# A fused attention and two-MLP kernel: P is transposed in the array's two halves, and the last key blocks and first moves of q come at other places

### Which function is being tuned?

```python
# q, k, v: (4, 8, 576, 64) float32; tau = 0.02
scores = matmul(q, k.transpose(0, 1, 3, 2)) / sqrt(64)
thresh = max(scores, axis=-1, keepdims=True) - tau
scores = where(scores >= thresh, scores, -1e9)
attn = exp(scores - max(scores, axis=-1, keepdims=True))
attn = attn / (sum(attn, axis=-1, keepdims=True) + 1e-9)
x = matmul(attn, v).transpose(0, 2, 1, 3).reshape(2304, 512)
h = x @ w_in                       # (512, 2048)
g = where(h >= 1, h, where(h <= -1, 0, (h + 1) ** 2 / 4))
x = g @ w_out                      # (2048, 512)
h = x @ w2_in
out = (h - tanh(h)) @ w2_out
```

### What does the change do?

P of a tile was transposed by four full-array transposes into one bank, with one bank for each of the two tiles of a step. Now each block of 128 x 128 is transposed as two of 64 rows, one in each half of the array's rows, and the halves write to two banks; both tiles share the two banks. ScalarE copies them with a view that puts the halves together, and waits for both tiles of a step. The last key blocks of a step's pair of tiles are transposed a step later, ahead of `turn_main`, in one visit with the turns of q and k; for some pairs the first turn of q and k is a step earlier. At the start, the small moves of the last queries of pair 0 are issued behind the loads of pair 2, with a semaphore of their own.

```diff
--- before.py
+++ after.py
@@ -182,6 +182,7 @@
         pool_passed = sem("pool_passed")
 
         first_moved = sem("first_moved")
+        first_last_moved = sem("first_last_moved")
 
         block = ctx.enter_context(nc.Block())
 
@@ -257,7 +258,9 @@
 
             if p == 1:
                 return [(0, 0)] * 4
-            return [(TPP * p - p % 2 - 14 + 2 * y, 0) for y in range(4)]
+
+            first = 16 if p % 2 == 0 and p > 2 else 14
+            return [(TPP * p - p % 2 - (first, 12, 10, 8)[y], 0) for y in range(4)]
 
 
 
@@ -315,6 +318,15 @@
                 return pt_first[:, 4 * head:4 * head + 4, r * P:(r + 1) * P]
             slots = pt_second[:, 0:8 * G2].rearrange("p (s c) -> p s c", c=G2)
             return slots[:, 4 * head:4 * head + 4, (r - 2) * P:(r - 1) * P]
+
+        def pt_bank(t):
+
+
+            return ps_pt[:, :, 4 * D * (t % 2):4 * D * (t % 2 + 1)]
+
+        def last_blocks(b, t0):
+
+            return [t for t in (t0 - 6, t0 - 5) if t % TPP in (1, 3, 5, 7, 8) and tile_lives(b, t)]
 
         def pt_rem(t):
             r = (t % TPP) // 2
@@ -371,6 +383,9 @@
                              near[native(0), first:S].bitcast(F32)).then_inc(moved, 16)
                 sp.dma_start(far[other(1), first:4 * P].bitcast(F32),
                              near[native(1), first:4 * P].bitcast(F32)).then_inc(moved, 16)
+
+            def last_queries(p, half, moved):
+                near, far = q_near(p, half), q_far(p, half)
                 for to, rows in ((far, other(1)), (near, native(1))):
                     sp.dma_start(to[rows, LAST_ONCE_MORE].bitcast(F32),
                                  near[native(1), LAST].bitcast(F32)).then_inc(moved, 16)
@@ -384,6 +399,10 @@
                     sp.wait_ge((first_hi_done, first_lo_done)[half], 4)
                     far_queries(0, half, DIRECT_TILES // 2 * P, first_moved)
 
+            def move_first_last():
+                for half in range(2):
+                    last_queries(0, half, first_last_moved)
+
             def move_k(p):
                 for half, part in ((0, K_HI_PART), (1, K_LO_PART)):
                     sp.wait_ge(split_done, NSPLIT * (p - 1) + part)
@@ -393,6 +412,7 @@
                 for half, part in ((0, Q_HI_PART), (1, Q_LO_PART)):
                     sp.wait_ge(split_done, NSPLIT * (p - 1) + part)
                     far_queries(p, half, 0, q_moved)
+                    last_queries(p, half, q_moved)
 
             def load_chunk(m):
 
@@ -418,6 +438,7 @@
             load_qk(1)
             move_first()
             load_qk(2)
+            move_first_last()
             move_k(1)
             move_q(1)
             load_v(0)
@@ -608,22 +629,22 @@
                     act.wait_ge(o_ready, group)
 
             def copy_main(b, t):
-                act.wait_ge(main_turned, TPB * b + t + 1)
+
+                act.wait_ge(main_turned, TPB * b + t - t % 2 + 2)
                 pt_free(b, t)
-                bank = ps_pt[:, t % 2, :]
+                bank = pt_bank(t).rearrange("p h (k c) -> p h k c", c=D)
                 if t % TPP < 8:
-                    nc.scalar.activation(pt_main(t), bank.rearrange("p (k c) -> p k c", c=P),
+                    nc.scalar.activation(pt_main(t).rearrange("p k (h c) -> p h k c", h=2), bank,
                                          ACT.Copy).then_inc(main_copied, 1)
                 else:
                     o = pt_second[:, 0:8 * G2].rearrange("p (h k c) -> p h k c", h=2, c=G2)
-                    nc.scalar.activation(o[:, :, :, 2 * P:G2],
-                                         bank.rearrange("p (k h c) -> p h k c", h=2, c=REM),
-                                         ACT.Copy).then_inc(main_copied, 1)
-
-            def copy_rem(b, t):
-                act.wait_ge(rem_turned, UPP * PPB * b + unit_of(t) + 1)
+                    nc.scalar.activation(o[:, :, :, 2 * P:G2], bank, ACT.Copy).then_inc(
+                        main_copied, 1)
+
+            def copy_rem(b, t, nth):
                 pt_free(b, t)
-                nc.scalar.activation(pt_rem(t), ps_rem[:, 0:P], ACT.Copy).then_inc(rem_copied, 1)
+                nc.scalar.activation(pt_rem(t), ps_rem[:, nth * P:(nth + 1) * P],
+                                     ACT.Copy).then_inc(rem_copied, 1)
 
             def copy_o(b, u, g):
                 act.wait_ge(o_ready, 2 * (PPB * b + u) + g + 1)
@@ -650,13 +671,15 @@
                 else:
                     nc.scalar.activation(act_out[:, slot, 0:width], h, ACT.Tanh).then_inc(act_done, 1)
 
-            def visit(b, rems, t):
-
-                turns = turns_at(b, t)
+            def visit(b, t0):
+
+                rems, turns = last_blocks(b, t0), turns_at(b, t0)
+                if rems:
+                    act.wait_ge(rem_turned, UPP * PPB * b + unit_of(rems[-1]) + 1)
                 if turns and rems:
                     act.wait_ge(prep_turned, 4 * turns[-1][0] + turns[-1][1] + 1)
-                for r in rems:
-                    copy_rem(b, r)
+                for nth, r in enumerate(rems):
+                    copy_rem(b, r, nth)
                 for p, y in turns:
                     copy_turn(p, y)
 
@@ -665,7 +688,7 @@
                 for t in (t0, t0 + 1):
                     if tile_lives(b, t):
                         exponent(b, t)
-                visit(b, [t for t in (t0 - 6, t0 - 5) if t % TPP == 8 and tile_lives(b, t)], t0)
+                visit(b, t0)
                 for t in (t0 - 4, t0 - 3):
                     if tile_lives(b, t):
                         copy_main(b, t)
@@ -673,8 +696,6 @@
                     u = t // TPP - 1
                     if pair_lives(b, u) and t % TPP in O_COPY_AT:
                         copy_o(b, u, O_COPY_AT.index(t % TPP))
-                visit(b, [t for t in (t0 - 4, t0 - 3) if t % TPP in (1, 3, 5, 7)
-                          and tile_lives(b, t)], t0 + 1)
                 if known(b) and b == B and j in ACT_STEP:
                     act_chunk(0, 0, ACT_STEP.index(j), FIRST)
 
@@ -928,7 +949,9 @@
                 n, par, i = TPB * b + t, t // TPP % 2, t % TPP
                 p = PPB * b + t // TPP
                 if n == DIRECT_TILES:
-                    pe.wait_ge(first_moved, K_MOVES + Q_MOVES)
+                    pe.wait_ge(first_moved, K_MOVES + 4 * 16)
+                elif n == 8:
+                    pe.wait_ge(first_last_moved, 4 * 16)
                 elif i == 0 and p:
                     pe.wait_ge(k_moved, K_MOVES * p)
                     pe.wait_ge(q_moved, Q_MOVES * p)
@@ -973,49 +996,45 @@
             def turn_main(b, t):
                 n = TPB * b + t
                 pe.wait_ge(norm_done, n + 1)
-                if positive(n - 1):
-                    pe.wait_ge(main_copied, n - 1)
+                if t % 2 == 0 and positive(n):
+
+                    pe.wait_ge(main_copied, n)
                 src = prob[:, unit_of(t) % NUB, :]
                 src = src[:, S + REM:2 * S] if head_of(t) else src[:, 0:4 * P]
                 for kt in range(4):
-                    last = nc.tensor.transpose(ps_pt[:, t % 2, kt * P:(kt + 1) * P],
-                                               src[:, kt * P:(kt + 1) * P], ident[:])
+                    for half in range(2):
+                        rows = slice(D * half, D * half + D)
+                        last = nc.tensor.transpose(pt_bank(t)[:, half, kt * D:(kt + 1) * D],
+                                                   src[rows, kt * P:(kt + 1) * P],
+                                                   ident[rows, rows])
                 last.then_inc(main_turned, 1)
 
-            def turn_rem(b, t):
-                nc.tensor.transpose(ps_rem[:, 0:P], prob[:, unit_of(t) % NUB, 4 * P:5 * P],
+            def turn_rem(b, t, nth):
+                nc.tensor.transpose(ps_rem[:, nth * P:(nth + 1) * P],
+                                    prob[:, unit_of(t) % NUB, 4 * P:5 * P],
                                     ident[:]).then_inc(rem_turned, 1)
 
-            def visit(b, rems, t):
-
-                turns = turns_at(b, t)
+            def visit(b, t0):
+
+                rems, turns = last_blocks(b, t0), turns_at(b, t0)
                 if not (rems or turns):
                     return
 
-                if turns_before(b, t):
-                    pe.wait_ge(prep_copied, turns_before(b, t))
-                copied = UPP * PPB * b + units_before(rems, t)
+                if turns_before(b, t0):
+                    pe.wait_ge(prep_copied, turns_before(b, t0))
+                copied = UPP * PPB * b + (unit_of(rems[0]) if rems else UNITS_BEFORE[t0])
                 if positive(copied):
                     pe.wait_ge(rem_copied, copied)
-                for r in rems:
-                    turn_rem(b, r)
+                for nth, r in enumerate(rems):
+                    turn_rem(b, r, nth)
                 for p, y in turns:
                     turn_prep(p, y)
 
-            def units_before(rems, t):
```

(16 more changed lines are left out.)

### What did one profiled run look like?

The page is one execution under the profiler, slowest core; times in us unless marked ns, Lnnn a source line. Parts: engine busy times, 40 slices in busy tenths (PEclk is TensorE's granted clock), DMA queues, the critical chain, the costliest instruction groups (busy, mean ns, idle before and its releaser), DMA issues.

```text
span 1096.0 us, 17216 instructions
## 1 busy us (share of the span) xinstructions
PE 1075.3 (98%) x6272; PEld 896.4 (82%) x6272; DVE 651.3 (59%) x1484; ACT 399.8 (36%) x734; POOL 299.3 (27%) x349
## 2 busy tenths in 40 slices
PE   6999999999999999999999999999999999999998
PEld 5777777777799999888888888899998888888886
DVE  6999999999677545445445677634334334334332
ACT  4778787887544322322322322211111111111111
POOL 3666666767964000000000375600000000000000
PEclk8999999999999999999999999999999999999999
DMA  6744464543260000000000032100001001001001
GB/s 130 171 105 107 99 147 94 113 92 93 70 208 1 1 1 1 1 1 1 1 1 1 23 97 93 58 1 1 28 1 30 1 1 39 1 1 39 1 1 39
DMA packets 103939, 51.72 MB, mean 47 GB/s; under 512 B 65968, under 2 KB 95920, under 8 KB 103856
## 3 DMA queue, kind: packets, MB, share of 16 engines
q1 hardware_dynamic: 102672, 50.33, 18.4%
q10 hardware_dynamic: 1184, 0.30, 0.1%
HBM read 30.93 MB, written 4.72 MB: 33 GB/s over the span
## 4 chain that ended last, share of the span: by engine, by line
PE 89%; DVE 6%; issue 2%; ACT 1%; DMA 1%; SPq 1%; ACTq 0%; DVEq 0%
PE ps_h L1069 36%; PE ps_y L1095 35%; PE ps_o L1048 6%; PE ps_scores L965 6%; PE ps_pt L981 4%; DVE neg_max L760 3%; PE ps_rem L898 1%; DVE prob L776 1%; PE ps_rem L986 1%; DMA qk_raw<-in_k_dram 0%; DMA qk_raw<-in_q_dram 0%; DVE x_halves L849 0%; ACT turned L590 0%; DVE row_sum L784 0%; SPq L375 0%
## 5 line engine op out<-in xcount | busy, mean ns | idle before, releaser
L1069 PE MATMUL ps_h<-x_halves,w_late 128*128 128x512 f32 (+1 forms) x1440 | 315.9, 368 | 0.0
L1069 PEld LDWEIGHTS ps_h<-x_halves,w_late 128*128 128x128 f32 x1440 | 263.7, 188 | 36.2
L651 ACT ACTIVATE act_out<-ps_h 128x512 f32<-128x512 f32 (+1 forms) x80 | 44.4, 555 | 330.5 <-PE ps_h L1069 328.9
L1095 PE MATMUL ps_y<-g_hi,w_late 128*128 128x512 f32 (+1 forms) x480 | 146.4, 367 | 0.0
L1095 PE MATMUL ps_y<-w_late,g_hi 128*128 128x512 f32 x432 | 142.2, 390 | 0.0
L807 DVE TENSOR_TENSOR act_out<-ps_h,act_out 128x512 f32<-128x512 f32 (+1 forms) x80 | 51.0, 637 | 144.4 <-ACT act_out L651 144.4
L813 DVE CAST g_hi<-act_out 128x512 fp32r<-128x512 f32 (+1 forms) x160 | 79.7, 498 | 90.5 <-PE ps_y L1095 87.3
L816 DVE TENSOR_TENSOR g_lo<-act_out,g_hi 128x512 fp32r<-128x512 f32 (+1 forms) x160 | 123.2, 770 | 5.5
L467 POOL TENSOR_SCALAR prob<-prob,row_inv 128x576 f32<-128x576 f32 x144 | 105.7, 745 | 72.7 <-DVE row_inv L792 69.1
L644 ACT ACTIVATE act_out<-ps_h,neg_one 128x512 f32<-128x512 f32 (+1 forms) x80 | 51.7, 647 | 192.5 <-PE ps_h L1069 192.4
L601 ACT ACTIVATE expd<-ps_scores,neg_max 128x576 f32<-128x576 f32 x144 | 102.0, 741 | 52.0 <-DVE neg_max L760 52.0
(11 more groups left out here) (98 smaller groups left out, 1652.4 us busy)
## 6 DMA issues: line engine op xcount, KB each, us to landing
w_raw<-in_moe_w_in_dram SPq DMA_DIRECT2D x24, 256.0 KB, 3.0
w_raw<-in_moe_w_out_dram SPq DMA_DIRECT2D x24, 256.0 KB, 3.3
qk_raw<-in_k_dram SPq DMA_DIRECT2D x32, 144.0 KB, 3.0
out_dram<-xy SPq DMA_DIRECT2D x18, 256.0 KB, 2.9
qk_raw<-in_q_dram SPq DMA_DIRECT2D x30, 144.0 KB, 3.6
v_keys<-in_v_dram SPq DMA_DIRECT2D x32, 128.0 KB, 2.4
halves_odd<-halves_odd SPq DMA_DIRECT2D x16, 144.0 KB, 2.5
halves_odd<-halves_odd SPq DMA_DIRECT2D x16, 128.0 KB, 2.4
```

The costliest lines, as they stand in the source:

```text
L1069: last = nc.tensor.matmul(ps_h[:, c % 2, 0:width], w_in_block(w, c, kt), x_halves[:, x, kt, 0:width], start=kt == 0 and (w, x) == (0, 0), ...
L1095: last = nc.tensor.matmul(o, stays, moves, start=c == 0 and (w, g) == (0, 0), stop=c == NC - 1 and (w, g) == (1, 0))
```

### How fast was the old version?

| what | value |
|---|---|
| profiled execution | 1097.83 us |
| its span | 1096.0 us |
| TensorE matmuls busy | 1075.3 us (98%) |
| VectorE busy | 651.3 us (59%) |
| ScalarE busy | 399.8 us (36%) |
| GpSimd busy | 299.3 us (27%) |
| from 60 to 100 us: TensorE, VectorE, ScalarE, GpSimd | 39.65, 36.90, 31.85, 27.70 us of 40 |
| from 100 to 150 us: the same | 49.57, 46.51, 39.98, 34.48 us of 50 |
| from 350 to 390 us: the same | 39.86, 21.71, 12.83, 0.00 us of 40 |
| granted TensorE clock | 0.88 in the first 20 us, 0.93 from 20 to 60 us, 1.00 after |

### What happened to the run time?

About level: a run takes 0.28% more time than it did.

The changed kernel took 1100.64 us (median of 8 runs, 1099.75 to 1102.87) beside 1098.10 us of the kernel before in the same sessions. The ratio is 1.0028, with a 95% interval of 1.0019 to 1.0037: slower by 0.28%. The profiled execution took 1102.04 us, one of the longer ones.

What follows compares the result with a forecast made beforehand. In attention, until about 288 us, VectorE and TensorE were taken to bound the kernel in turns. From 1098.0 us, 11.5 for late steps and 2 for the start came off and 0.5 for banks was added: 1085 us, range 1077 to 1096.

Steps and rivals of the forecast that it cites:

- Eight transposes of 0.11 us become eight pairs, 0.25 to 0.3 us less: Transposes of P in attention: halves side by side save some 0.25 us per late step, 0.3 us with the shared visit.
- 38 late steps: Attention steps where VectorE's row maximum waits for TensorE's scores; 0.3 us saved in each gives about 11.5 us.
- The 19.6 us for which the row maximum waits for the scores is what a faster TensorE can give back: Attention: VectorE's row maximum waits 19.6 us in 38 cases, the most a faster TensorE can give back.
- Last key blocks and turns share one visit and save a little: Attention's late steps: the shared visit and scores following same-half transposes lift the saving from 0.25 to 0.3 us.
- The start brings 2 us: Kernel start: four issues moved behind the load of q; 2.5 us counted, 2 us after other engines' bounds.
- The shared banks cost 0.5 us: Attention: ScalarE copies only once the second tile is turned, and matmuls may wait for the copies; 0.5 us lost.
- The strongest way to the other side: Transposes of P: half loads do not overlap, 1.76 us a step instead of 0.88; 1125 us; slower by over 0.2% had 0.09.

### Why was the prediction wrong?

The forecast was 1085 us, 1077 to 1096, with 0.86 for faster. The kernel came out at 1100.64 us, 0.28% slower.

The main cause of the outcome is the move of the last key blocks to a step later. With four buffers of P, the mask of a tile cannot write before the last key block of the pair of tiles four buffers back is transposed. That block now stands in the mask's own step, behind up to twelve matmuls of attention. The mask waits up to 0.9 us, and the step of tiles 2 and 3 goes from 3.57 to 4.12 us. With this move alone and the first turns of q and k that go with it, full transposes and the old start, the kernel took 1105.57 us, 7.6 us more than before. With all of the change and a fifth buffer it took 1092.80 us (0.9952 of before), and the mask's waits were gone. With four buffers, but the blocks transposed in the same visit in their own step and the first turns back at theirs, it took 1094.73 us (0.9969). Late in attention nine steps take 34.75 us before, 34.92 us with the change, 33.70 us with the change and a fifth buffer, and 33.72 us with the change and the blocks in their own step: the late blocks cost 1.2 us in each such period.

Point by point:

- "Eight transposes of 0.11 us become eight pairs, 0.25 to 0.3 us less": right in kind and too small. The sixteen halves took 0.52 us until the scores, where the eight full ones took 0.88 us. The forecast multiplied this by 38 late steps; the 38 waits lie in 31 steps, as in seven of them both row maxima waited, and the longest wait, 2.97 us, is the one at the start that was counted apart. Even with the masks freed by a fifth buffer the whole change brought 5 us (1092.80 us beside 1097.92), not 13.
- "The 19.6 us for which the row maximum waits for the scores is what a faster TensorE can give back": this step failed. I read a wait for TensorE's scores as a lack of TensorE time. With the halves alone, put into the kernel before, it took 1100.68 us, and a period of nine steps stayed at 34.83 us (34.74 before). The last key block between the transposes and the scores waited for ScalarE to copy a turn of k out of its bank; it started 2.55 us after the row maximum, 2.69 us before, so that 0.14 us was left of the 0.36 us by which the transposes were shorter, and 0.08 us at the scores. TensorE, busy at 99% there, hid a second chain only 0.2 us shorter. Another step of the period became 0.20 us longer (the point on the banks below).
- "Last key blocks and turns share one visit and save a little": this step failed, and it is the one that turned the sign. It saw the place of the blocks in TensorE's order and not that the mask's buffer hangs on them. The order does free the halves' saving: on top of it the halves and their banks brought 4.9 us (1.0070 to 1.0025). But its own cost, with full transposes, was 7.6 us.
- "The start brings 2 us": failed. The load of q began 2.65 us sooner (the forecast had up to 2.4 us from four issues and counted 2.5) and tile 6 came 2.3 us sooner, but tile 12 0.2 us later. Two things stand in the way in the trace: the next pair's moves ended no sooner (the last was issued by 25.82 us, 24.83 before), and TensorE was still at its lower clock up to about 35 us, where the kernel before had left it by 27 us. What each took was not parted. With the old start put back the ratio was 1.0025 in place of 1.0028.
- "The shared banks cost 0.5 us": they are not the main cause, since both kernels that kept them and freed the mask beat the kernel before by 0.3 to 0.5%. But they have a share in why the halves alone brought nothing: there ScalarE's copies of P began 0.21 us later, the twelve matmuls of attention behind them too, and that step went from 3.95 to 4.15 us. What the banks cost over the kernel was not measured apart.
- The strongest way to the other side was put on weight loads that do not overlap, at 1125 us. They overlap: a pair costs 0.065 us. The kernel did come out slower, but by another mechanism, which was not in the forecast.

Scores that waited up to 0.9 us for the last move of q at the start of an even pair looked like another cause. With q's last part split a step sooner that stretch of two steps went from 8.86 to 7.92 us, the next step from 3.62 to 4.45 us, and the time stayed (1100.51 us): it counted for nothing while the masks waited. Whether it counts once they are free was not run.

### What carries over to other kernels?

When an instruction is moved to a later step, list who waits for it by buffers freed, not only by data: a ring that was just deep enough in the old order becomes a wait, and a ring of five instead of four was worth 8.3 us here. A wait "for the scores" names the last link, not the engine that is short: follow the link's own waits back, and look for a second chain of nearly the same length before a saving is booked. And take a change of several parts apart, as here the late blocks cost 7.6 us by themselves and the halves on top of them gave back 4.9 us, while the halves alone gave nothing.

### What did the runs show of the hardware?

At the start TensorE ran at its lower clock for different lengths of time. Windows of TensorE with the granted clock (the third value from the end, ahead of the DMA share and GB/s), in the kernel before:

```profile
16.00:20.00 4.00, 1.81 (x12) 0.50 0.95 206
24.00:28.00 4.00, 3.76 (x36) 0.83 0.42 93
```

A window of the changed kernel and lines of its timeline:

```profile
24.00:28.00 4.00, 3.23 (x25) 1.00 0.51 113
30.51 0.44 PE L988 MATMUL ps_scores<-k_far,halves_odd 64*128 64x288 f32 x1
30.75 0.44 PE L988 MATMUL ps_scores<-k_far,halves_odd 64*128 64x288 f32 x1
35.17 0.29 PE L988 MATMUL ps_scores<-k_far,halves_odd 64*128 64x288 f32 x1
35.30 0.29 PE L988 MATMUL ps_scores<-k_far,halves_odd 64*128 64x288 f32 x1
```

The changed kernel's record says 1.00, but its scores still start 0.24 us apart at 30.5 us (288 columns at 1.2 GHz), and 0.13 us apart, as at 2.4 GHz, only by 35 us; the kernel before was at 0.13 us by 27 us. The pitch of equal matmuls showed the clock where the record did not. The kernel with five buffers was as late (34 us), the one with the old start was not (26 us), and yet the old start was no faster in the median. Why the clock rose at different times stays open.

Before the last key blocks that follow attention's matmuls, TensorE stands idle for 0.4 to 0.5 us, put down to issue (24.2 us in 57 cases in the changed kernel). The Trainium skill states in "TensorEngine Tiling (Array Packing)", Key Properties, that a change of the tiling mode drains the engine. The trace agrees in that each such pause stands where the array's split changes, from 128*64 to 128*128; no run here shows that the change is the reason.
